# Moving the threshold select of tile a ahead of the next tile's second MAX8 on VectorE (top-k attention feeding two mixtures of experts)

### What is the reference?

```python
batch, n_heads, seq, head_dim = (4, 8, 576, 64)

def _attn_ref(q, k, v):
    B, H, S, D = q.shape
    top_k = 32
    scale = 1.0 / np.sqrt(D)
    scores = scale * np.matmul(q, k.transpose(0, 1, 3, 2))
    kth = np.partition(scores, -top_k, axis=-1)[..., -top_k:-top_k + 1]
    mask = scores >= kth
    scores = np.where(mask, scores, -1000000000.0)
    scores = scores - np.max(scores, axis=-1, keepdims=True)
    attn = np.exp(scores)
    attn = attn / (np.sum(attn, axis=-1, keepdims=True) + 1e-09)
    return np.matmul(attn, v).astype(np.float32)

def reference(**kwargs):
    ...
    x = np.ascontiguousarray(attn_out.transpose(0, 2, 1, 3)).reshape(B * S, H * D)
    x = _moe_ref(x=x, **moe_kwargs)
    return _moe2_ref(x=x, **moe2_kwargs)
```

### What was edited?

In VectorE's list of a step, `select` of tile a (of the duo one step behind) changes places with `second8` of tile a (of the present duo): it now runs directly behind `third8` of tile b. Nothing else is changed.

```diff
             s24_a, s24_b = each(strike24)
             select_a, select_b = each(select)
-            steps(dve, [(1, second_b), (0, first_a), (1, s24_a), (1, s16_b), (1, fourth_a), (1, third_b), (0, second_a),
-                        (1, select_a), (0, first_b), (1, s24_b), (0, s16_a), (1, fourth_b), (0, third_a),
+            steps(dve, [(1, second_b), (0, first_a), (1, s24_a), (1, s16_b), (1, fourth_a), (1, third_b), (1, select_a),
+                        (0, second_a), (0, first_b), (1, s24_b), (0, s16_a), (1, fourth_b), (0, third_a),
                         (1, select_b), (LAG_E, mask_last)],
                   lambda m: xT_odd(early_tiles(m)), LAG_O)
```

### What does the profiler show before the change?

One profiled execution on the slowest core, in us unless ns is written; L12 is line 12 of the kernel. 1 busy time (PEld: TensorE's weight loads), 2 busy tenths in 40 slices (PEclk: granted clock), 3 DMA queues, 4 the chain that ended last, 5 costly groups with the idle time before them and its releaser, 6 DMA issues.

```text
span 1095.7 us, 20890 instructions
## 1 busy us (share of the span) xinstructions
PE 934.0 (85%) x6032; PEld 634.8 (58%) x6032; DVE 808.3 (74%) x1870; ACT 617.3 (56%) x1199; POOL 709.2 (65%) x900
## 2 busy tenths in 40 slices
PE   3888888888888888888888887766699999899995
PEld 1555555555555555555555563223387787788884
DVE  6999999999999999999999964018525443444331
ACT  5788888788888888888888751111414321321110
POOL 2799998999899899899899951003234344344443
PEclk9999999999999999999999998967799999999998
DMA  9910011011011011011101008899524534433332
GB/s 349 401 45 24 24 46 44 0 44 44 0 44 44 0 44 44 0 44 44 39 6 44 0 1 321 351 421 425 225 31 108 117 48 110 108 41 41 41 42 31
DMA packets 21585, 105.12 MB, mean 96 GB/s; under 512 B 2944, under 2 KB 4016, under 8 KB 12464
## 3 DMA queue, kind: packets, MB, share of 16 engines
q1 hardware_dynamic: 13696, 84.54, 19.6%
q0 software_dynamic: 7136, 11.20, 7.8%
q10 hardware_dynamic: 720, 8.98, 2.2%
HBM read 88.37 MB, written 16.07 MB: 95 GB/s over the span
## 4 chain that ended last, share of the span: by engine, by line
PE 37%; DVE 35%; issue 15%; ACT 5%; DMA 5%; DVEq 1%; POOL 1%; SPq 0%; ACTq 0%; POOLq 0%
PE psum L805 12%; DVE arena L996 9%; DVE arena L980 5%; PE psum L810 5%; PE psum L523 5%; PE psum L564 5%; DVE arena L988 5%; DVE arena L1003 4%; ACT arena L829 3%; DVE arena L992 3%; DVE arena L1009 3%; DMA arena<-w_soft 2%; PE psum L794 2%; DMA arena<-xs_rows,arena 2%; DVE w_lo L1207 1%
## 5 line engine op out<-in xcount | busy, mean ns | idle before, releaser
L1289 POOL TENSOR_SCALAR arena<-arena 128x576 bf16<-128x576 f32 x142 | 246.7, 1737 | 46.8 <-DVE arena L1009 25.2
L564 PE MATMUL psum<-arena 128*128 128x130 f32 (+3 forms) x1600 | 226.4, 283 | 0.2 <-ACT arena L855 0.2
L564 PEld LDWEIGHTS psum<-arena 128*128 128x128 f32 (+3 forms) x1600 | 186.1, 179 | 43.1 <-ACT arena L855 13.6
L523 PE MATMUL psum<-arena 64*128 64x288 f32 (+1 forms) x640 | 112.0, 461 | 90.1 <-DVE arena L988 85.7
L1298 POOL TENSOR_TENSOR arena<-arena 128x576 f32<-128x576 f32 x142 | 178.5, 1277 | 0.0
L960 ACT ACTIVATE h_hi<-psum 128x512 fp32r<-128x512 f32 x80 | 43.6, 596 | 215.1 <-PE psum L794 215.1
L836 ACT ACTIVATE arena<-psum,arena 128x576 bf16<-128x576 f32 x144 | 106.6, 740 | 83.3 <-DVE arena L980 83.0
L1237 DVE COPY arena<-psum 128x512 f32 x41 | 28.4, 692 | 164.4 <-PE psum L810 144.3
L805 PE MATMUL psum<-w_hi,h_hi 128*128 128x512 f32 x320 | 134.1, 419 | 5.5 <-DVE arena L1237 2.8
L805 PE MATMUL psum<-w_lo,h_hi 128*128 128x512 f32 x320 | 128.6, 402 | 0.0
L523 PEld LDWEIGHTS psum<-arena 64*128 64x128 f32 (+1 forms) x640 | 44.4, 179 | 138.4 <-DVE arena L988 113.3
(11 more groups left out here) (192 smaller groups left out, 1591.4 us busy)
## 6 DMA issues: line engine op xcount, KB each, us to landing
weights<-w_soft SPq DMA_DIRECT2D x21, 1024.0 KB, 16.2
arena<-qkv SPq DMA_DIRECT2D x15, 1189.0 KB, 5.2
weights<-w_top SPq DMA_DIRECT2D x12, 1024.0 KB, 27.1
arena<-w_soft SPq DMA_DIRECT2D x11, 1024.0 KB, 11.8
weights<-w_top SPq DMA_DIRECT2D x3, 2048.0 KB, 18.7
weights<-w_top ACTq DMA_DIRECT2D x3, 2048.0 KB, 7.7
out<-arena SPq DMA_DIRECT2D x1, 4864.0 KB, 18.2
arena<-w_top SPq DMA_DIRECT2D x4, 1024.0 KB, 27.6
```

What stands on the lines that cost most here:

```text
L523: last = nc.tensor.matmul(bank(2 * (t % 2) + x, SH)[q0:q0 + rows, :], qT[u][half, w * P + q0:w * P + q0 + rows], kT[u][half, h * SH:(h + 1 ...
L564: last = nc.tensor.matmul(o_place(n, k)[0:rows, :], wT[0:kr, t % 2, kc, q0:q0 + rows], v_, start=(kc == 0), stop=(kc == KC - 1))
L1289: nc.gpsimd.tensor_scalar(keep[t % 2], s_sb[t % S_SLOTS], kth_sb[:, t % S_SLOTS:t % S_SLOTS + 1], None, ALU.is_ge) \
```

### How long did it take before?

| | before |
|---|---|
| median of 3 runs | 1096.47 us (1096.23 to 1097.52) |
| profiled execution, its own time | 1097.52 us |
| its span | 1095.7 us |
| VectorE (DVE) busy over the span | 808.3 us (74%) |
| GpSimd (POOL) busy over the span | 709.2 us (65%) |
| TensorE (PE) busy over the span | 934.0 us (85%) |
| ScalarE (ACT) busy over the span | 617.3 us (56%) |
| select L1009: min / median / max of 144 | 223 / 229 / 1012 ns |

### What was expected?

VectorE was taken to bound the attention (busy 519.84 of 520 us). Losses of 53 x 0.11 = 6 us and 15 x 0.36 = 5.4 us, less about 2 us, gave net 9.5 us: 1106 us, range 1098 to 1113.

### Faster or slower?

The edit cost 0.94% of the run time.

The kernel with the moved select took 1107.86 us (median of 6 runs, 1105.99 to 1109.22) against 1097.34 us (1096.23 to 1099.43) of the kernel before in the same comparison: ratio 1.0094, 95% interval 1.0081 to 1.0108. It is slower by 10.5 us, or 0.9%. The profiled execution took 1109.94 us, its span is 1108.1 us.

The account below looks back on a forecast made before the run.

Parts of the forecast that it names:

- What bounds the stage: Attention, 100 to 620 us: VectorE busy 519.84 of 520 us, so a delay in its round reaches the end almost unreduced.
- No gain from the earlier threshold: GpSimd's mask of tile a: already starts after the select for other reasons, so a select 0.68 us earlier gains nothing.
- The main cause: Select of tile a: moved from 405.82 to 405.14, it runs inside GpSimd's second multiply and ends behind it.
- the one collision with the multiply in the trace before: Last steps: select begun at 640.47 inside L1298 took 1.01 us instead of 0.23, ending 0.04 us behind the multiply.
- 53 ordinary steps: Attention's ordinary steps: the moved select loses 0.07 us, others up to 0.15 apart; 53 x 0.11 = 6 us.
- the steps after a duo of three outputs: GpSimd runs late there: select would end at 117.06 instead of 116.70, losing 0.36 us; 15 x 0.36 = 5.4 us.
- some 2 us of collisions: Select of tile b in those 15 steps: may miss a present collision of 0.15 us, about 2 us back.
- Why it came back in each step: GpSimd's multiplies are started by the select of tile b, shift with VectorE's round, and the collision returns each step.
- The other side: Select of tile a: if overlaps of a few tenths are let through, only 2 us are left, 1094.5 us; faster 0.04.

### Why was the prediction right?

It was right in direction, in size and in its mechanism, that the moved select runs into a multiply of GpSimd and waits for its end. Some terms are off, and one was left out. "Tile a" and "tile b" are the two tiles of a step; the select is the small VectorE instruction L1009 that picks each row's threshold; the multiply is GpSimd's L1298 of 128x576 elements, once for each tile.

- **What bounds the stage.** The prediction held that VectorE fills the attention, so that a delay in its round reaches the end almost unreduced. VectorE was busy 519.84 of the 520 us from 100 to 620 us before and 519.94 after. From the first select of tile b to the last, the attention grew by 8.4 us (620.0 to 628.4 us), and the kernel by 10.5 us.
- **No gain from the earlier threshold.** The threshold of tile a came earlier, and nothing became faster by it: GpSimd's mask of tile a stands in its list behind work that isn't done by then. In one step of the kernel after, the select ends at 392.31 us, and the mask starts at 394.27 us, right behind GpSimd's work for the outputs.
- **The main cause.** The select reads two tensors from SBUF, the constant table of ranks and the maxima found so far. Moved 0.68 us ahead, it begins while GpSimd runs its multiply of 128x576 elements, and it waits until that ends. In the kernel after, 69 of the 72 selects of tile a begin inside a multiply (2 before), and all of them end 0.04 to 0.05 us behind its end. Together the 144 selects take 46.5 us instead of 36.1 us. With one of the two tensors in PSUM for 71 of the 72 selects of tile a, and the order as moved, 68 of the 71 begin inside a multiply, none of them took over 0.25 us, and the kernel took 1095.17 us instead of 1107.86. With GpSimd's multiply cut to 448 columns and VectorE's list as in the kernel after, all but the last select of tile a began behind the multiply and took 0.231 us in the mean, and the attention ended 13.6 us earlier. With the select one MAX8 deeper in the multiply it still ended at the multiply's end, and the kernel took 1152.57 us.
- **Two inputs in SBUF.** "SBUF — State Buffer" of the Trainium skill, section "Who interferes with whom", states that a VectorE instruction with two SBUF inputs contends with a GpSimd instruction that reads SBUF, while one with at most one such input, outside the two-port modes, does not. Its section "Summary: rules for kernel authors" states that in such a pair the second to issue is blocked until the first finishes. The traces agree: 0.60 us against 0.22 us for the same select begun inside the multiply, with both tensors in SBUF or one of them in PSUM, and with both in SBUF an end 0.04 to 0.05 us behind the multiply's in all 69 cases. The per-row scalar, which stayed in SBUF beside one tensor in the PSUM form, brought no wait.
- **The sizes.** The prediction read the price from the one collision with the multiply in the trace before, a select of 1.01 us that ended 0.04 us behind the multiply. It expected 0.11 us in each of 53 ordinary steps, 6 us; measured were 0.13 us each in the mean, 7.1 us (the 13.4 us beyond 0.23 us, less 5.5 us of the three-output steps and 0.8 us of the last one, which was there before too). The ordinary step that it read had its select 0.42 us behind the multiply's end, and most have it 0.34 to 0.36 us behind, so that a select moved by 0.68 us loses some 0.07 us more in them. For the steps after a duo of three outputs it expected 0.36 us in 15 of them, 5.4 us; there were 15 at 0.37 us in the mean, 5.5 us. It expected the selects of tile b to lose some 2 us of collisions; they lost 2.1 us. The 144 selects took 10.4 us more, against a forecast of 9.5 us (1106 us) and a measured 10.5 us (1107.86 us).
- **What it left out, and some luck.** The attention itself grew by 8.4 us only. The prediction put at nothing what the move gives back beside the selects. In the kernel before, VectorE waited a little ahead of tile a's second MAX8, 0.7 and 0.3 us in two early steps and up to 0.1 us in two steps of most passes of the loop. With the select ahead of that MAX8 most of this is gone, some 2 us over the attention. That leaves about 2 of the measured 10.5 us for the time behind the attention, where nothing was changed: that stretch took 452.6 us in the profiled execution before, 456.8 us after, and 454.2 to 458.7 us with four other kernels whose changes lie in the attention too. So the agreement of 10.4 with 10.5 us is partly luck.
- **Why it came back in each step.** The wait doesn't push the select clear of the multiply in later steps, because GpSimd's mask and multiplies start from the select of tile b in the same round. In ordinary steps the mask starts 0.21 to 0.22 us behind the end of that select, in the kernel before as in the kernel after; with three outputs it starts later, right behind GpSimd's own work. What delays VectorE's round delays them with it.
- **The other side.** The prediction also named what would follow if an overlap of a few tenths were let through: 1094.5 us, from tile b's collisions alone. The moved order with one tensor in PSUM comes close to that case, and took 1095.17 us (1091.19 to 1098.1). The old order with the same table in PSUM measured 1093.54 us, so the medians can't show this small gain. The attention does: its last select starts at 639.4 us in the first of these two kernels and at 642.2 us in the second, and tile b's selects take 17.2 against 18.6 us.

### What carries over to other kernels?

When VectorE and GpSimd run side by side, look at which VectorE instructions read two tensors from SBUF, and at what GpSimd does when they begin; a tiny one can cost several times its own length if it begins inside a long GpSimd instruction, and in a full round that is lost in every step. Before moving such an instruction, lay the two timelines beside each other at the new place, and look for a rare case of the collision in the trace at hand: its end beside the other engine's end gives the price. One operand in PSUM took the collision away here; the read was ordered behind TensorE's writes to the same bank.

### What was unexpected?

- The moved select one piece deeper, with an idle wait for its own operand of about 0.2 us, lost nothing by that wait: the release at the multiply's end absorbed it. The cost was 0.67 us a step, about the length of the MAX8 that now stands behind the release.
- A select that begins just ahead of the end of one small GpSimd instruction can wait for the end of the next: at 111.98 us one began 0.08 us ahead of the end of a group of 128x1 operations, and took 0.38 us, until 0.05 us behind the end (112.31) of the first small multiply L1319 after it. Fourteen selects of tile b did so in the kernel before.
- The select doesn't wait for the end of a whole row of GpSimd's instructions. Two more L1319 followed that one without a gap, and the select was done before the next of them ended (112.56). The last step of the kernel with the select one piece deeper shows the same with the long multiplies:

```profile
692.79 2.51 POOL L1298 TENSOR_TENSOR arena<-arena 128x576 f32<-128x576 f32 x2
...
693.87 0.25 DVE L1009 SCALAR_TENSOR_TENSOR arena<-arena 128x25 f32<-128x25 f32 x1
```

The select begins 0.20 us before the end (694.07) of the first of the two multiplies and ends at 694.11 us, while the second runs from 694.03 to 695.30 us. In the other steps of that kernel, and in the kernel after, a select that meets a multiply begins inside the second of the two, so that the end of both is also the end of the one it met.
